# Loading k and b by tokens and multiplying by turned decays, in place of transposing the scaled k and b

**Profiler page.** The page is one execution under the profiler, slowest core; times in us unless marked ns, Lnnn a source line. Parts: engine busy times, 40 slices in busy tenths (PEclk is TensorE's granted clock), DMA queues, the critical chain, the costliest instruction groups (busy, mean ns, idle before and its releaser), DMA issues.

```text
span 1200.6 us, 49322 instructions
## 1 busy us (share of the span) xinstructions
PE 1146.6 (95%) x22128; PEld 1066.9 (89%) x22128; DVE 565.8 (47%) x962; ACT 565.1 (47%) x1348; POOL 496.4 (41%) x559
## 2 busy tenths in 40 slices
PE   4777999999999999999999999999999999999998
PEld 3667999999999999998999999999999999999888
DVE  5665634644544544552563463463454454443120
ACT  2653355356345445445435526535534634543515
POOL 6663146137137226316316415513703712721706
PEclk9988999999999999999999999999999999999999
DMA  6553124123222323313313313312422222320302
GB/s 187 151 153 98 45 83 116 45 67 91 69 74 79 90 59 78 105 56 75 102 50 85 104 40 89 110 46 67 109 57 77 81 81 64 85 51 15 87 14 66
DMA packets 99569, 96.08 MB, mean 80 GB/s; under 512 B 50976, under 2 KB 82464, under 8 KB 98976
## 3 DMA queue, kind: packets, MB, share of 16 engines
q1 hardware_dynamic: 99360, 92.94, 28.0%
HBM read 85.03 MB, written 3.93 MB: 74 GB/s over the span
## 4 chain that ended last, share of the span: by engine, by line
PE 92%; DVE 4%; issue 1%; ACT 1%; POOL 0%; DMA 0%; ACTq 0%; DVEq 0%
PE bank L598 35%; PE bank L466 20%; PE bank L639 14%; PE bank L621 8%; PE bank L483 3%; PE bank L490 3%; PE bank L506 2%; PE bank L496 2%; PE bank L544 2%; PE bank L572 2%; DVE t_b L811 2%; ACT x_b L660 0%; DVE room L875 0%; DVE suf L779 0%; POOL x_b L435 0%
## 5 line engine op out<-in xcount | busy, mean ns | idle before, releaser
L447 POOL TENSOR_TENSOR gl<-room,gh 128x256 fp32r<-128x256 f32 x192 | 147.9, 772 | 168.8 <-ACT room L740 168.2
L811 DVE TENSOR_TENSOR t_b<-bank,level 128x512 bf16<-128x512 f32 x120 | 82.6, 688 | 238.8 <-PE bank L466 238.8
L453 POOL TENSOR_TENSOR wl<-room,wh 128x320 fp32r<-128x320 f32 x192 | 170.1, 886 | 15.5 <-ACT wh L660 13.9
L660 ACT ACTIVATE x_b<-bank 128x512 bf16<-128x512 f32 x120 | 71.8, 598 | 151.2 <-PE bank L466 150.7
L598 PE MATMUL bank<-x_hi,w_hi 128*128 128x256 f32 x648 | 118.8, 292 | 6.5 <-issue 5.1
L639 PE MATMUL bank<-wh,gh 128*128 128x320 f32 x384 | 121.9, 317 | 0.0
L740 ACT ACTIVATE gh<-bank 128x256 fp32r<-128x256 f32 x192 | 73.9, 385 | 101.6 <-PE bank L598 100.9
L639 PE MATMUL bank<-wl,gh 128*128 128x320 f32 x384 | 118.3, 308 | 0.0
L639 PE MATMUL bank<-wh,gl 128*128 128x320 f32 x384 | 118.2, 308 | 0.0
L598 PE MATMUL bank<-x_hi,w_in_hi 128*128 128x256 f32 x576 | 115.3, 308 | 0.9 <-DVE x_hi L880 0.9
L875 DVE TENSOR_TENSOR room<-bank,room 128x256 f32<-128x256 f32 x144 | 60.9, 423 | 113.8 <-PE bank L598 113.7
(11 more groups left out here) (120 smaller groups left out, 2470.5 us busy)
## 6 DMA issues: line engine op xcount, KB each, us to landing
room<-wo SPq DMA_DIRECT2D x192, 160.0 KB, 2.3
st<-bk SPq DMA_DIRECT2D x24, 512.0 KB, 4.1
dec<-wdec SPq DMA_DIRECT2D x24, 260.0 KB, 3.5
ak<-a_in SPq DMA_DIRECT2D x48, 128.0 KB, 4.1
r<-rv_in SPq DMA_DIRECT2D x24, 256.0 KB, 2.9
v<-rv_in SPq DMA_DIRECT2D x24, 256.0 KB, 3.1
tv<-vt_in SPq DMA_DIRECT2D x48, 80.0 KB, 2.7
vu<-vt_in SPq DMA_DIRECT2D x48, 80.0 KB, 2.7
```

Source lines behind the costliest of these rows:

```text
L447: pool.tensor_tensor(gl[:, n % M2 % GT, :], gr[:, n % GR, :], gh[:, n % M2 % GT, :], ALU.subtract).then_inc(gl_ok, 1)
L453: pool.tensor_tensor(wl[:, n % WS, :], wr[:, n % WR, :], wh[:, n % WS, :], ALU.subtract).then_inc(wl_ok, 1)
L660: return nc.scalar.activation(o, i, ACT.Copy, scale=scale)
L811: nc.vector.tensor_tensor(t_b[:, :, :], pt(P_T), wide(level_mask[x]), ALU.mult).then_inc(e_t, 1)
```

**Timings so far.**

| what | before |
|---|---|
| median of 3 runs | 1205.01 us (1202.42 to 1205.37) |
| the profiled execution | 1202.61 us, span 1200.6 us |
| PE busy | 1146.6 us (95%) |
| DVE busy | 565.8 us (47%) |
| ACT busy | 565.1 us (47%) |
| POOL busy | 496.4 us (41%) |
| DMA | 96.08 MB, mean 80 GB/s |
| chain that ended last | PE 92%, DVE 4%, issue 1%, ACT 1% |

**Reference program.**

```python
for t in range(S):                      # B, H, S, D = 4, 8, 768, 40
    y[:, :, t] = einsum('bhd,bhde->bhe', rt, state)
    Sa = einsum('bhde,bhe->bhd', state, at)
    state = state * wt[:, :, None, :] - einsum('bhd,bhe->bhde', Sa, bt) + einsum('bhd,bhe->bhde', vt, kt)
x = y.transpose(0, 2, 1, 3).reshape(3072, 320)
h = maximum(maximum(x @ w1, x @ w2), x @ w3)      # 320 -> 768
x = h @ w_out                                     # 768 -> 320
h = x @ w_in                                      # 320 -> 2048
out = (h * tanh(softplus(h))) @ w_out2            # 2048 -> 320
```

**Patch.** The inputs k and b also come by tokens (`kb_in`, 512 KB per step) and are loaded straight into `kb`. ScalarE copies the decays `after` to `xf`, TensorE transposes them once (`ft`), and VectorE multiplies `kb` by them in place (`kb`, ninth slot, counted from 0). The entries `bt` and `kt` go; `ak` moves from slot 10 to 8, `s0` from 8 to 10, S1 from 9 to 11. GpSimd goes on scaling the other b and k.

```diff
@@ the order of work
-        SLOT = ("z P", "u", "P", "s", "sum ru", "P", "y", "decay S0 P O0", "s0", "S1 S2 P O1", "ak", "S3 P O2", "rv", "S4 P", "bt kt P", "")
-        CHAIN, NEXT = ("z", "u", "s", "sum", "ru", "y", "decay"), ("s0", "ak", "rv", "bt", "kt")
+        SLOT = ("z P", "u", "P", "s", "sum ru", "P", "y af", "decay S0 ft P O0", "ak", "kb S2 P O1", "s0",
+                "S1 S3 P O2", "rv", "S4 P", "P", "")
+        CHAIN, NEXT = ("z", "u", "s", "sum", "ru", "y", "decay"), ("s0", "ak", "rv", "af", "ft", "kb")
...
@@ transfers
+            def load_kb(g):
+                if g >= 1:
+                    sp.wait_ge(p_y, g)
+                sp.dma_start(kb[:, :, :, :], kb_in[g]).then_inc(kb_landed, 16)
...
                 if kind == "scatter":
                     if x == 0:
+                        if g + 1 < NS:
+                            load_kb(g + 1)
                         if g + 2 < NS:
                             load_r(g + 2)
...
@@ TensorE
                     pe.wait_ge(e_s0, ends(g))
+                    pe.wait_ge(e_kb, g + 1)
                     tiles(P_C, v, r[g % 2]).then_inc(p_rv, 1)
-                if kind == "bt":
-                    pe.wait_ge(e_ak, g + 1)
-                    turned(P_D, st[g % 2][:, 0, :, :]).then_inc(p_bt, 1)
-                if kind == "kt":
-                    pe.wait_ge(e_rv, g + 1)
-                    turned(P_C, st[g % 2][:, 1, :, :]).then_inc(p_kt, 1)
+                if kind == "ft":
+                    pe.wait_ge(af_ok, g + 1)
+                    pe.wait_ge(e_ru, g)
+                    turned(P_C, after_f).then_inc(p_ft, 1)
                 if kind == "s0":
                     pe.wait_ge(t0_ok, g)
+                    pe.wait_ge(e_kb, g + 1)
...
                 if kind == "z":
-                    pe.wait_ge(e_kt, g + 1)
+                    pe.wait_ge(e_kb, g + 1)
+                    pe.wait_ge(e_rv, g + 1)
...
@@ ScalarE
-                if kind == "bt":
-                    act.wait_ge(p_bt, g + 1)
-                    for h in range(2):
-                        for par, rows in enumerate(HALF):
-                            final = copy(kb[HALF[1 - h], h, par::2, 0:D], pt(P_D)[rows, h::2, 0:D])
-                    final.then_inc(e_bt, 1)
+                if kind == "af":
+                    act.wait_ge(suf_ok, g + 1)
+                    act.wait_ge(p_u, 2 * g)
+                    copy(after_f[:, :, :], after).then_inc(af_ok, 1)
...
@@ VectorE
                         dve.wait_ge(scaled, 2 * g)
+                        dve.wait_ge(af_ok, g)
...
-                if kind == "kt":
-                    dve.wait_ge(p_kt, g + 1)
-                    for h in range(2):
-                        for par, rows in enumerate(HALF):
-                            final = nc.vector.tensor_copy(kb[HALF[h], h, par::2, 0:D], pt(P_C)[rows, h::2, 0:D])
-                    final.then_inc(e_kt, 1)
+                if kind == "kb":
+
+                    dve.wait_ge(p_ft, g + 1)
+                    dve.wait_ge(kb_landed, 16 * (g + 1))
+                    for par, rows in enumerate(HALF):
+                        turned = bank[P_C][rows, :].rearrange("p (j h c) -> p h j c", j=NJ, h=2)[:, :, :, 0:D]
+                        for rr in HALF:
+                            some = kb[rr, :, par::2, 0:D]
+                            final = nc.vector.tensor_tensor(some, some, turned, ALU.mult)
+                    final.then_inc(e_kb, 1)
```

More of the change, by code:

```diff
@@ L39, with recurrence_and_experts @@
 SCATS = 10
-def recurrence_and_experts(nc, a_in, bk, wdec, rv_in, vt_in, w1, w2, w3, wo1, wi2, wo2, out):
+def recurrence_and_experts(nc, a_in, bk, kb_in, wdec, rv_in, vt_in, w1, w2, w3, wo1, wi2, wo2, out):
     with ExitStack() as ctx:
@@ L82, in recurrence_and_experts @@
         n_b, x_b, xt_b, t_b = (sb(n, [PB, NPP, C], BF16) for n in ("n_b", "x_b", "xt_b", "t_b"))
-        rf, rl_b, yt_b = xf, x_b, n_b
+        rf, rl_b, yt_b, after_f = xf, x_b, n_b, xf
         zt, ut, s0 = (sb(n, [PB, NPP, C]) for n in ("zt", "ut", "s0"))
         ys = ut
+        after = suf[:, 2:].rearrange("p (n c) -> p n c", n=NPP)[:, :, 0:C]
         x_t = sb("x_t", [PB, KT, NT])
@@ L135, in recurrence_and_experts @@
         rf_ok, rl_ok, p_yt, e_yt = (sem(n) for n in ("rf_ok", "rl_ok", "p_yt", "e_yt"))
-        p_ak, e_ak, p_rv, e_rv, p_bt, e_bt, p_kt, e_kt = (sem(n) for n in ("p_ak", "e_ak", "p_rv", "e_rv", "p_bt", "e_bt", "p_kt", "e_kt"))
+        p_ak, e_ak, p_rv, e_rv, af_ok, p_ft, e_kb, kb_landed = (sem(n) for n in ("p_ak", "e_ak", "p_rv", "e_rv", "af_ok", "p_ft", "e_kb", "kb_landed"))
         p_z, e_z, p_u, e_u, p_s, e_s, t0_ok, p_s0, e_s0 = (sem(n) for n in ("p_z", "e_z", "p_u", "e_u", "p_s", "e_s", "t0_ok", "p_s0", "e_s0"))
@@ L356, in _ @@
             load_vt(0)
+            load_kb(0)
             load_st(1)
@@ L398, in scale @@
             def scale(g, part):
-                after = suf[:, 2:].rearrange("p (n c) -> p n c", n=NPP)[:, :, 0:C]
                 b, k = (st[g % 2][:, i, :, :] for i in range(2))
@@ L576, in chain @@
                     pe.wait_ge(e_x, NX * (g + 1))
-                    pe.wait_ge(e_bt, g + 1)
+                    pe.wait_ge(e_ak, g + 1)
                     tiles(P_D, zt, xf).then_inc(p_u, 1)
@@ L645, in run @@
                     pe.wait_ge(s_const, NC_FIRST)
-                if kind in ("n", "seed", "t", "g", "x0", "r", "yt", "c", "ak", "rv", "bt", "kt", "s0"):
+                if kind in ("n", "seed", "t", "g", "x0", "r", "yt", "c", "ak", "rv", "ft", "s0"):
                     prepare(kind, g, x)
@@ L761, in clear @@
                 nc.vector.memset(s0[:, :, :], 0.0)
-                for t in (kb, tv):
-                    nc.vector.memset(t[:, :, :, D:C], 0.0)
+                nc.vector.memset(tv[:, :, :, D:C], 0.0)
                 for h, rr in enumerate(HALF):
@@ L899, in token_rows, with by_token @@
         return _np.stack([_np.ascontiguousarray(h).reshape(NS, PB, NPP, D) for h in (t[:, :, ::-1], t)], axis=1)
+    def by_token(k, b):
+        k, b = (t.reshape(BP, 2, NP, 2, NCH, C, D).transpose(0, 4, 3, 5, 1, 2, 6).reshape(NS, 2, C, NPP, D) for t in (k, b))
+        t = _np.stack([_np.stack([k[:, 0], b[:, 1]], axis=2), _np.stack([b[:, 0], k[:, 1]], axis=2)], axis=1)
+        return _np.pad(t, [(0, 0)] * 5 + [(0, C - D)]).reshape(NS, PB, 2, NPP, C)
     x = {k: _np.asarray(v) for k, v in inputs.items()}
@@ L904 @@
         "bk": _np.stack([steps(x[n], 0.0) for n in "bk"], axis=2),
+        "kb_in": by_token(x["k"], x["b"]),
         "wdec": _np.pad(steps(x["w"], 1.0), [(0, 0)] * 3 + [(1, 0)]),
```

**Estimate beforehand.** The prediction took TensorE to bound the kernel where the change acts. From 1205 us it took 11 us off for transposes and added 3 us of waits, giving 1197 us, with a range of 1191 to 1207.

**Outcome.** Slower: a run takes 0.56% more time than it did.

The changed kernel takes 1210.53 us (median of 6 runs, 1208.58 to 1213.0) against 1204.82 us: a ratio of 1.0056, 95% interval 1.0043 to 1.0068. It is slower by 5 to 8 us, where 8 us less was forecast. The profiled execution took 1213.0 us, with a span of 1211.2 us against 1200.6, so its trace shows 10.6 us of loss, more than the medians do; the single executions of either kernel differ by about 4 us.

A forecast was written before the change was run, and what follows sets the result against it.

The forecast's parts named there:

- one price for 24 steps: Transposes in the middle stretch: four fewer, worth about 0.47 us per step, times 24 steps, 11 us off the path.
- 3 us of waits: VectorE in part of the even steps, serving maxima and ak's mask besides the products: some tenths each, 3 us in all.
- premise that TensorE bounds the kernel: Middle stretch: TensorE busy 943.9 of 950 us, so only work taken from it or waits before it move the end.
- the transposes' price: TensorE, each step: eight transposes removed, four added; eight hold it 0.93 us, so four are worth about 0.47 us.
- load and products: kb's 512 KB load lands in 4.1 us; four VectorE products take 2.0 us, with half a microsecond of slack in odd steps.
- a load that lands late: Load 2 us later blocks VectorE, delaying fifth-level mask and s0: 0.8 us over 24 steps, 1213 us; chance of slower 0.12.

**Why the prediction was wrong.**

**The main cause.** The change costs about 10 us in the preparations of steps 0, 1 and 2, which run before any expert work is there to hide them, and gives back only about 3 us in the later steps. With those three preparations made the old way and all others the new way the kernel took 0.9974 of the time before (1200.72 us); with the change everywhere it took 1.0056 (1210.53 us). The difference of 0.8% is 9.9 us. The intervals leave some 3 us either way on that difference. In the traces z of step 2, the first matmuls of that step's chain, stands at 99.96 us before and at 111.07 after.

**Step that failed: one price for 24 steps.** The forecast took the middle stretch of the trace, where TensorE is busy 943.9 of 950 us, and multiplied the 0.47 us of four transposes there by 24: 11 us off, 3 us of waits on, 8 us of gain. So it had the first three preparations at a gain of some 1.4 us (three times 0.47), where they cost 9.9, and its premise that TensorE bounds the kernel does not hold there. In the first 110 us TensorE waits for VectorE, ScalarE and GpSimd in turn; there an operation counts by its place in that chain. The change moved work into it:
- Each preparation inverts a triangular matrix in five levels of matmuls, a mask on VectorE, matmuls and a copy on ScalarE. The four new products stand on VectorE ahead of the fifth level's mask, and s0 (the state, turned by TensorE), which waits for the products too, now stands with ScalarE's two copies (0.88 us) inside that level. The stretch from the first product of the fifth level to the stage behind the levels (x0) grew from 3.07, 2.55 and 3.07 us to 4.30, 5.57 and 6.43, 7.6 us in all, of which some 0.6 us in step 2 is a load that lands late. With products of one column there it was 3.08, 4.74 and 4.79, and the ratio fell from 1.0056 to 1.0034. With s0 and ak back in their old places too it was 3.07, 3.11 and 4.26, at a ratio of 1.0021; that last step is clear in the trace, but by the times alone it isn't resolved.
- The transposes taken away there had run while GpSimd's subtraction (1.53 us) was under way. From x0 to the last stage (c) the three preparations are as long as before (0.1 us less in sum): nothing was gained.
- From c to z they took 1.90, 2.31 and 1.91 us before and 3.12, 3.11 and 2.39 after, at a lower granted clock (last section). How far that is the change's doing is open.

**Step that was half right: the transposes' price.** Eight held TensorE for 0.85 us in odd and 0.93 in even steps, four hold it for 0.41, so 0.44 to 0.52 us per step are saved where experts run, as forecast. But in odd steps that time came back as a wait. Between the two last stages (yt and c), 0.85 us of transposes went and the stretch became 0.25 us shorter (5.05 to 4.80): GpSimd makes the low parts that the down projections need, just behind a 1.55 us subtraction for the recurrence, and TensorE now arrives before them. The waits show 0.39 us for it in each of 10 odd steps, 3.9 us in all, where the kernel before had none. When that subtraction was cut to an eighth the stretch fell to 4.23 us and the ratio from 1.0056 to 1.0018. Taking k's four transposes out of the kernel before, and adding nothing, gained 4.8 us, where 11 were forecast for four; its odd steps gained 0.05 us each, its even steps 0.42, and its first three preparations were 3.6 us longer in the trace. The sum of the later steps by the trace: two steps gain 0.25 + 0.82 us between yt and c and pay 0.82 for the new transposes, 0.25 us, ten times 2.5; the kernel with the first three preparations made the old way was 2.9 us shorter from step 3's scatter to step 23's (939.5 against 942.4).

The Trainium skill says this in general in "Perfetto Trace Analysis", section Optimization Strategies: while the matmul engine waits for others, the engines that block it are what to work on. The traces agree: GpSimd is busy only 41% of the span, and TensorE waited 0.39 us for it in each of ten odd steps.

**Step that was right: load and products.** The products take 1.97 us (2.0 forecast), the load lands in 3.7 us, and VectorE waited for it 2.4 us in the whole execution, four times.

**The way to the other side that was named, a load that lands late** (1213 us), is near the measured time for another reason. With kb loaded only once the kernel took 1212.59 us, a ratio of 1.0079: no time came back. The agreement is luck.

**What stays open.** Of the 11.1 us that the three preparations lose in the trace, 7.6 stand on the stretch from the fifth level to x0, which the two runs with a changed start tested. The 1.1 us ahead of the fifth level weren't followed up, and the slower stretch from c to z (2.5 us) was read from traces and not tried by itself. With the first three preparations made the old way it took 3.15 us in the third of them, where the kernel before has 1.91 in the same order of work, so a part of the 2.5 us can be chance. And idle gaps of TensorE with no releaser, of 0.7 to 4.0 us, stand at different places of the first 95 us from trace to trace, so the parts don't add up to better than some 2 us.

**What to carry to other kernels.**

Before multiplying a saving by the number of steps, look which steps have the filler that the price was read in; the first and last ones may be a bare chain, where the order on every engine counts and work taken from the engine that is busiest elsewhere can give nothing. Ask also who is next: an engine busy for 41% of the span can be the limit of one stage, and its row stands in that stage alone, not in the shares. A new operation on an idle engine is free only if what stands behind it in that engine's order can wait.

**What the runs showed of the hardware.**

Where work was removed from TensorE, other work on it ran slower. The first unfilled preparation before, TensorE's timeline, from its last stage on:

```profile
36.83 0.44 PE L466 MATMUL bank<-t_b,xt_b 64*64 64x64 bf16 x16 [0.74 <-POOL x_b L435]
...
37.61 1.12 PE L506 MATMUL bank<-st,ak 64*64 64x64 f32 x32
```

And after:

```profile
38.53 0.63 PE L476 MATMUL bank<-t_b,xt_b 64*64 64x64 bf16 x16 [1.77 <-POOL x_b L445]
...
39.83 1.89 PE L516 MATMUL bank<-st,ak 64*64 64x64 f32 x32
```

The same 32 matmuls take 1.12 us and 1.89 us. Between 30 and 45 us the granted clock is 1.00 before, full speed at 2.4 GHz, and 0.77 after, so part of that time was at the 1.2 GHz level; what differs just ahead of it is that TensorE ran eight transposes and idled 0.74 us before, and idled 1.77 us after. Without k's four transposes and with nothing else changed, the same matmuls took 1.98 us, at a clock of 0.89 in these 15 us. That the activity of TensorE releases its clock is what the Trainium skill says in "TensorE: Matmul & The Clock Gate", section What's actually happening. These three traces agree.

The transposes alone don't settle it. With the first three preparations made the old way, the third of them ran the same eight transposes and idled the same 0.74 us as the kernel before, and its 32 matmuls were slow all the same:

```profile
99.36 1.95 PE L524 MATMUL bank<-st,ak 64*64 64x64 f32 x32
```

In the kernel before they took 1.12 us there. The granted clock from 98 us on was 0.53 in the one (to 101.3 us) and 1.00 in the other (to 101). Over the traces, c to z took 1.90 to 2.31 us in five of the six unfilled preparations made the old way and 3.15 in the sixth; in the fifteen made the new way it took 2.90 to 3.19 us in fourteen and 2.39 in one. So the slowdown goes with the change without being bound to it, and no run here varied the idle time alone.
